# Attention into a mixture of experts: x rows transposed and stored during the first choice, state summed in PSUM

## The diff under test

Each tile's transposed x stays in SBUF, in the room of w_out for 16 tiles and in a tile of its own for 8. The transposes to rows, their copies and stores come behind attention: ten tiles before the first count, one in each of the eight rounds, three before and three after the bases; four PSUM banks and four buffers (in the room of the scores) serve them. w_out is loaded behind the first expert's weights. The factors on k and q hold the whole decay within a sequence (five tables of q in place of one, six of k), so that the state is a plain sum that PSUM holds over the tiles of a sequence; ScalarE copies it, in two copies, and the sums on VectorE and the decays on GpSimd are gone. TensorE's order within a tile is scores, gate, attend, state. The experts' choice, keys and rank of tiles 0 to 19 are made by VectorE during the last tiles. The loop over the eight rounds is written out on TensorE. Hunks of declarations alone are left out.

```diff
@@ -42,9 +42,9 @@
     by_half = np.r_[0:H:2, 1:H:2]
     decay = np.where(lag[:, None, :] >= 0, gamma[None, :, None] ** np.maximum(lag, 0)[:, None, :], 0.0) * scale
     head = 2 * np.arange(H // 2)[None, :] + (s[:, None] >= D)
-    q_decay = gamma[head][:, :, None] ** (s[None, None, :] + 1.0) * scale
-    k_decay = gamma[None, :] ** (P - 1.0 - s[:, None])
-    s_decay = gamma[head] ** P
+    chunks = P * np.arange(S // P)
+    q_decay = gamma[head][:, None, :, None] ** (chunks[None, 1:, None, None] + s - S / 2.0) * scale
+    k_decay = gamma ** (S / 2.0 - chunks[None, :, None] - s[:, None, None])
     ones = np.ones((P, 1))
     parts = {
         "ident": np.eye(P),
@@ -152,9 +151,9 @@
         k_dec = [sb_early(f"k_dec{r}", [P, 512]) for r in range(2)]
         tables = sb_early("tables", [P, n_tables])
         state = [sb_early(f"state{r}", [P, PAIRS, P]) for r in range(2)]
-        state_dec = sb_early("state_dec", [P, PAIRS, P])
-        x_T = [sb_early(f"x_T{r}", [P, DM]) for r in range(2)]
-        x_out = [sb_early(f"x_out{r}", [P, DM]) for r in range(2)]
+        x_late = sb_early("x_late", [P, TILES - N2, DM])
+        x_T = [w_out_raw[:, n, :] if n < N2 else x_late[:, n - N2, :] for n in range(TILES)]
+        x_out = [scores[r // 2][:, 512 * (r % 2):512 * (r % 2) + 512] for r in range(4)]
         x_parts = [[sb_early(f"x_part{r}{z}", [P, KT, P], BF16) for z in "hml"] for r in range(2)]
         w_gate_hm = sb_early("w_gate_hm", [P, KT, 2 * E], BF16)
         w_gate_l = sb_early("w_gate_l", [P, KT, E], BF16)
@@ -331,6 +325,7 @@
             def load_kv(n):
 
                 wait(sp, av_done, n - 2)
+                wait(sp, st_done, states(n - 2))
                 then_plain(sp)
                 sp.dma_start(kv_in[n % 3].rearrange("p a c -> p (a c)"), kv[n]).then_inc(kv_ld[n % 3], 16)
 
@@ -349,9 +344,6 @@
                     sp.dma_start(w_gate_sb[:, :, :], w_gate.rearrange("(k p) e -> p k e", p=P)).then_inc(gate_ld, 16)
                 if feature_tile(n) is not None:
                     load_w_in(feature_tile(n))
-            for f in range(N2):
-                sp.dma_start(w_out_raw[:, f, :], w_out[f * P:f * P + P, :]).then_inc(wres_ld, 16)
-
             def load_expert(s):
 
                 sp.wait_ge(e_ok, s + 1)
@@ -374,6 +366,9 @@
 
             sp.wait_ge(lg_done, TILES)
             load_expert(0)
+            sp.wait_ge(tr_done, N2)
+            for f in range(N2):
+                sp.dma_start(w_out_raw[:, f, :], w_out[f * P:f * P + P, :]).then_inc(wres_ld, 16)
             with sp.Fori(0, E - 1) as j:
                 sp.wait_ge(wa_lo, j * N1 + N1)
                 sp.wait_ge(wb_lo, j * STEPS + N1)
@@ -408,7 +403,8 @@
                 v_in = kv_in[n % 3][:, 1, :]
                 for h in range(H):
                     c = slice(D * h, D * h + D)
-                    last = mm(bank[5][half(h), D * (h // 2):D * (h // 2) + D], k_dec[n % 2][:, c], v_in[:, c], start=True, stop=True)
+                    last = mm(bank[5][half(h), D * (h // 2):D * (h // 2) + D], k_dec[n % 2][:, c], v_in[:, c],
+                              start=(opens(n) and h < 2), stop=True, skip_group_check=True)
                 last.then_inc(st_done, 1)
 
             def attend(n):
@@ -434,15 +430,14 @@
             def transpose_x(n):
 
                 pe.wait_ge(xt_sb, n + 1)
-                wait(pe, lg_ev, n)
+                wait(pe, x_ev, n - 3)
                 for j in range(KT):
-                    last = nc.tensor.transpose(bank[6][:, P * j:P * j + P], x_T[n % 2][:, P * j:P * j + P], const("ident"))
+                    last = nc.tensor.transpose(bank[n % 4][:, P * j:P * j + P], x_T[n][:, P * j:P * j + P], const("ident"))
                 last.then_inc(tr_done, 1)
 
             def gate(n):
 
-                if n < TILES - 1:
-                    pe.wait_ge(x_ev, n + 1)
+                wait(pe, lg_ev, n if n < TILES - 1 else 0)
                 high, middle, low = x_parts[n % 2]
                 for part, have in ((high, xt_h), (middle, xt_m)):
                     pe.wait_ge(have, n + 1)
@@ -468,21 +463,23 @@
             pe.wait_ge(init_ok, 1)
             warm_up(3)
             score(0)
-            for n in range(TILES + 1):
-                if n == 2:
-                    pe.wait_ge(c_ld, 16)
-                if n >= 2:
-                    transpose_x(n - 2)
+            for n in range(TILES):
                 if n < TILES - 1:
                     score(n + 1)
-                if n < TILES and goes_on(n):
-                    add_state(n)
+                if n == 2:
+                    pe.wait_ge(gate_ok, 1)
                 if n >= 2:
                     gate(n - 2)
-                if n < TILES:
-                    attend(n)
-            transpose_x(TILES - 1)
+                attend(n)
+                if goes_on(n):
+                    add_state(n)
+            pe.wait_ge(c_ld, 16)
+            gate(TILES - 2)
+            for n in range(0, 4):
+                transpose_x(n)
             gate(TILES - 1)
+            for n in range(4, 10):
+                transpose_x(n)
 
             def count(n):
                 pe.wait_ge(mask_half_ok, n + 1)
@@ -628,16 +625,21 @@
                         up(g + STEPS + i, i, j + 1)
                     down(g + STEPS - 2 + i, STEPS - 2 + i, i)
 
-            pe.wait_ge(init_ok, 2)
-            pe.wait_ge(x_ev, TILES)
-            with pe.Fori(0, DIGITS) as n:
+            pe.wait_ge(lg_ev, TILES - 1)
+            for n in range(DIGITS):
                 count(n)
                 spread(n)
+                transpose_x(10 + n)
             totals(0)
+            for n in range(18, 21):
+                transpose_x(n)
             bases(0)
+            for n in range(21, TILES):
+                transpose_x(n)
             for m in range(GROUPS):
                 index_group(0, m)
             keep_clock(7)
+            pe.wait_ge(x_ev, TILES)
             for j in range(KT):
                 transpose_slot(0, 16 * TB, j)
             pe.wait_ge(win_lo, N2)
@@ -661,8 +663,14 @@
 
             def keep_xT(n):
 
-                wait(act, tr_done, n - 1)
-                copy(x_T[n % 2][:, :], xT_bank(n)[:, :]).then_inc(xt_sb, 1)
+                copy(x_T[n], xT_bank(n)[:, :]).then_inc(xt_sb, 1)
+
+            def keep_state(n):
+
+                act.wait_ge(st_done, states(n + 1))
+                for z in (slice(0, D), slice(D, P)):
+                    last = copy(state[(n + 1) % 2][z, :, z], bank[5][z, 0:PAIRS * D].rearrange("p (j d) -> p j d", j=PAIRS))
+                last.then_inc(state_ok, 1)
 
             def round_middle(n):
 
@@ -672,32 +680,34 @@
             def evacuate_x(n):
 
                 act.wait_ge(tr_done, n + 1)
-                wait(act, x_st[n % 2], 16 * (n // 2))
-                copy(x_out[n % 2][:, :], bank[6][:, :]).then_inc(x_ev, 1)
+                wait(act, x_st[n % 4], 16 * (n // 4))
+                copy(x_out[n % 4], bank[n % 4][:, :]).then_inc(x_ev, 1)
 
             def store_x(n):
 
                 act.wait_ge(x_ev, n + 1)
-                act.dma_start(x_rows[n * P:n * P + P, :], x_out[n % 2][:, :]).then_inc(x_st[n % 2], 16)
+                act.dma_start(x_rows[n * P:n * P + P, :], x_out[n % 4]).then_inc(x_st[n % 4], 16)
 
             def split_w_in(f):
 
                 act.wait_ge(win_ld[f % 2], 16 * (f // 2 + 1))
                 copy(w_in_s[0][:, :, f * P:f * P + P], w_in_raw[f % 2][:, :, :]).then_inc(win_hi, 1)
 
+            act.wait_ge(init_ok, 1)
             for n in range(TILES + 1):
                 if n >= 1:
                     round_high(n - 1)
+                    if goes_on(n - 1):
+                        keep_state(n - 1)
                     keep_xT(n - 1)
-                if n >= 2:
-                    evacuate_x(n - 2)
-                if n >= 1:
+                    if n == TILES:
+                        evacuate_x(0)
                     round_middle(n - 1)
-                if n >= 2:
-                    store_x(n - 2)
                 if n < TILES and feature_tile(n) is not None:
                     split_w_in(feature_tile(n))
-            evacuate_x(TILES - 1)
+            for n in range(1, TILES):
+                evacuate_x(n)
+                store_x(n - 1)
             store_x(TILES - 1)
 
             def split_a(g, i, slot):
@@ -715,6 +725,8 @@
                     act.wait_ge(w2_ld, 16 * (slot + 1))
                 if i == N1 // 2:
                     act.wait_ge(w2_rest_ld, 16)
+                if i == N1:
+                    act.wait_ge(wres_ld, 16 * N2)
                 raw = w2_raw[:, i, :] if i < N1 else w_out_raw[:, i - N1, :]
                 copy(wb[i % 2][0][:, :], raw).then_inc(wb_hi, 1)
 
@@ -829,49 +840,7 @@
                     vec.tensor_tensor(scores[n % 2][:, at], bank[2 * (n % 2) + z][:, :], table("decay")[:, at],
                                       ALU.mult).then_inc(masked, 1)
 
-            def next_state(n):
-
```

(118 more changed lines are left out.)

## What the kernel has to compute

```python
# q, k, v: [4, 8, 768, 64]
for t in range(S):
    state = gamma * state + einsum('bhd,bhe->bhde', k[:, :, t], v[:, :, t])
    y[:, :, t] = scale * einsum('bhd,bhde->bhe', q[:, :, t], state)
x = y.transpose(0, 2, 1, 3).reshape(3072, 512)
logits = x @ w_gate                         # 8 experts
for idx in argsort(-logits.flatten()):      # token, expert by falling logit
    ...                                     # taken if the token is free and the expert has < 384
out[mask] = relu(x[mask] @ w1[e]) @ w2[e]   # for each expert
h = out @ w_in                              # 512 x 2048
return where(h > 0, h, exp(min(h, 0)) - 1) @ w_out
```

## Where the time went without the edit

| what | before |
|---|---|
| median of 3 runs | 1048.31 us |
| profiled execution, its own time | 1048.63 us |
| its span in the trace | 1046.8 us |
| last matmul of attention ends | 118.96 us |
| last masks of the first choice begin | 129.11 us |
| indices of the first expert begin | 155.56 us |
| first expert's first matmul begins | 165.19 us |
| TensorE busy over the span | 1005.2 us (96%) |

### Profiler output for the unedited kernel

How to read it: one execution, slowest core, us unless ns; L and a number is a source line. 1 busy time by engine, 2 the same in 40 slices (tenths; PEclk the granted TensorE clock), 3 DMA queues, 4 the chain that set the end, 5 groups by cost and what they waited for, 6 DMA issues and landing times. The chain is left out here.

```text
span 1046.8 us, 19670 instructions
## 1 busy us (share of the span) xinstructions
PE 1005.2 (96%) x6876; PEld 884.1 (84%) x6876; DVE 630.9 (60%) x1624; ACT 505.5 (48%) x1025; POOL 389.7 (37%) x316
## 2 busy tenths in 40 slices
PE   8999639999999999999999999999999999999996
PEld 6888537888888888889888988888888888899995
DVE  5777666577556755676557655765567556852321
ACT  3555303365526563556345644555365526563653
POOL 5777303134422433243423342344234422434233
PEclk9999859999999999999999999999999999999998
DMA  8999723041002300050004100410031001300000
GB/s 315 327 327 334 271 80 111 2 157 35 31 0 78 112 0 30 2 188 0 30 0 160 30 30 0 160 30 30 0 137 53 20 10 54 137 0 31 1 1 31
DMA packets 32757, 87.53 MB, mean 84 GB/s; under 512 B 3280, under 2 KB 3408, under 8 KB 32720
## 3 DMA queue, kind: packets, MB, share of 16 engines
q1 hardware_dynamic: 25424, 68.16, 18.5%
q0 software_dynamic: 3840, 12.59, 3.7%
q10 hardware_dynamic: 3456, 6.29, 1.6%
HBM read 74.44 MB, written 12.58 MB: 83 GB/s over the span
## 5 line engine op out<-in xcount | busy, mean ns | idle before, releaser
L559 PE MATMUL bank<-sb_yTh,sb_w_in_h 128*128 128x384 f32 x512 | 177.1, 346 | 0.0
L1241 POOL TENSOR_TENSOR sb_wb0l<-sb_w_out_raw,sb_wb0h 128x512 fp32r<-128x512 f32 x64 | 89.8, 1403 | 222.6 <-ACT sb_wb0h L654 222.6
L561 PE MATMUL bank<-sb_yTh,sb_w_in_l 128*128 128x384 f32 x512 | 172.2, 336 | 0.0
L560 PE MATMUL bank<-sb_yTl,sb_w_in_h 128*128 128x384 f32 x512 | 171.9, 336 | 0.0
L1241 POOL TENSOR_TENSOR sb_wb1l<-sb_w_out_raw,sb_wb1h 128x512 fp32r<-128x512 f32 x64 | 87.7, 1371 | 144.1 <-ACT sb_wb1h L654 144.0
L1057 DVE SCALAR_TENSOR_TENSOR bank<-bank,sb_h_pos 128x384 f32<-128x384 f32 x128 | 72.2, 564 | 96.1 <-ACT bank L740 93.5
L736 ACT ACTIVATE sb_h_neg<-bank 128x384 f32<-128x384 f32 x128 | 62.7, 490 | 79.4 <-PE bank L561 78.2
L559 PEld LDWEIGHTS bank<-sb_yTh,sb_w_in_h 128*128 128x128 f32 x512 | 96.3, 188 | 3.3
L560 PEld LDWEIGHTS bank<-sb_yTl,sb_w_in_h 128*128 128x128 f32 x512 | 96.3, 188 | 2.4
L561 PEld LDWEIGHTS bank<-sb_yTh,sb_w_in_l 128*128 128x128 f32 x512 | 96.1, 188 | 0.0
L1241 POOL TENSOR_TENSOR sb_wb1l<-sb_w_raw,sb_wb1h 128x512 fp32r<-128x512 f32 x32 | 41.1, 1284 | 105.5 <-ACT sb_wb1h L654 105.5
(11 more groups left out here) (256 smaller groups left out, 2642.1 us busy)
## 6 DMA issues: line engine op xcount, KB each, us to landing
sb_w_raw<-in_moe_w SPq DMA_DIRECT2D x14, 2048.0 KB, 10.9
sb_qk_in<-in_qk SPq DMA_DIRECT2D x24, 512.0 KB, 6.7
sb_kv_in<-in_kv SPq DMA_DIRECT2D x24, 512.0 KB, 5.8
x_rows<-sb_x_out ACTq DMA_DIRECT2D x24, 256.0 KB, 6.4
sb_w_in_raw<-in_w_in SPq DMA_DIRECT2D x16, 256.0 KB, 6.2
sb_w_out_raw<-in_w_out SPq DMA_DIRECT2D x16, 256.0 KB, 7.0
sb_w_raw<-in_moe_w SPq DMA_DIRECT2D x4, 1024.0 KB, 6.2
sb_tables<-in_consts SPq DMA_DIRECT2D x1, 774.0 KB, 5.2
```

The lines of the kernel that those rows point to most:

```text
L559: mm(o, high[:, j, :], a[0][:, j, :], start=(j == 0), stop=False)
L560: mm(o, high[:, j, :], a[1][:, j, :], start=False, stop=False)
L561: last = mm(o, low[:, j, :], a[0][:, j, :], start=False, stop=(j == KT - 1))
L1241: gp.tensor_tensor(wb[i % 2][1][:, :], raw, wb[i % 2][0][:, :].bitcast(F32), ALU.subtract).then_inc(wb_lo, 1)
```

## A guess before measuring

TensorE was taken to bound attention, with the DMA engines close behind. Terms 14 + 1 - 1.5 - 1 + 2 summed to some 15 us less: 1033 us, range 1026 to 1040.

## On the chip

The kernel now needs 3.9% more time.

The changed kernel takes 1089.61 us (median of 4 runs, 1088.08 to 1091.45) against 1048.2 us for the kernel before (4 runs): 1.039 times the time before, 95% interval 1.038 to 1.040. The forecast was 1033 us. The profiled execution took 1088.08 us, its span is 1086.3 us.

A forecast was written before the change was run, and what follows sets the result against it.

The forecast's parts named there:

- the experts stay as they are: Eight experts after the gather: the prediction gave them no term, so no change in their time was counted.
- The forecast's own way to a slower kernel: Transfers hold attention's tile near 4.5 us and 24 late copies and stores stretch the choice by 10 us: 1055 us.
- Attention was to give back 17 us: Attention: a tile falls from 4.62 to 3.9 us, so 24 tiles give back 17 us.
- the larger tables: Start of attention: tables the first scores wait for grow by 1.04 MB, costing 3 us; net gain 14.
- The size of a tile's TensorE work: Attention: without transposes and two gaps, about 3.8 us of TensorE are left per tile; 3.9 us taken.
- The last stores were to hold the gather for 1 us: After the choice: the last stores meet the first expert's weights and may hold the gather for 1 us.
- the early keys: Behind attention: keys of 20 tiles are made early, worth some 2.5 us, of which 1 us stays.
- the first ten transposes: Behind attention: they stand ahead of the first count, about 1 us a tile; 1 us of the keys' gain stays.
- Eight rounds were to lose 1.5 us: Choice: a transposed tile costs 1.09 us against 0.93 us of TensorE idle per round; eight rounds lose about 1.5 us.
- The clock was to rise: From 125 to 155 us: the half clock may rise as TensorE has more to do, giving back 1 to 4 us; 2 summed.

## Looking back

### Why the forecast was wrong

**The main cause: VectorE's loop over the experts came to lie badly in its program.** The change removes instructions of VectorE ahead of that loop (the state's sums among them), so the loop began 56 instructions earlier, at number 316 in place of 372. The loop runs seven times, so it is branched back to six times, and at each of these VectorE now stood still for 2.4 and 2.1 us at the loop's head, 27.2 us in all, with nothing in the profile that it waited for. TensorE sat idle for about 3.5 us each time (21.0 us in all) and ran at 1.2 GHz for some 3 us behind it, and the experts took 917.0 us in place of 881.6: 35.4 of the 39.5 us by which the span grew. Four semaphore increments without any use, put ahead of the loop, removed every one of these waits and brought the kernel from 1089.6 to 1054.3 us; the same four behind the loop left the waits and 1084.9 us. The kernel before, with 200 such increments, which put its loop 256 instructions behind the bad place, got the same waits at the same two instructions and took 1090.8 us; these two are one run each. So the place is the cause, and neither the moved buffers nor the late loads are.

That the waits are for code is read from the queue of instructions: 42 to 44 packets in the kernels with these waits, 12 or 13 in those without. They come at the waits: in the changed kernel one packet falls into each of the two waits of the pass looked at, and from 300 to 900 us the three kernels with the waits have 25 packets each, while the kernel before and the one with four increments ahead have none. The Trainium skill, Runtime: NRT & Kernel Launch, section Instruction fetch mechanics, says that most engines hold two blocks of 256 instructions each, fetched in sequence, and that a branch back to a block no longer held stalls. The runs agree: by these figures, as an estimate, a loop of 309 instructions that begins just ahead of a block's end would touch three blocks and find the first of them gone at each branch back, and the second wait comes two instructions behind the first, where the next block would begin. Starts at 316 and 572, which are 256 apart, stall, and starts at 320 and 372 do not; where a block ends and how large it is, no run here measures beyond that.

**The step that failed first: that the experts stay as they are.** The forecast summed attention, the choice and the gather to 15 us less, 1033 us, and gave the remaining 880 us no term and no reason for that. They took 35.4 us more. Nothing in the profile of before showed the risk as a wait. It could be seen only as a property of the program: a long loop, and fewer instructions ahead of it. With the waits gone the kernel still took 6 us more than before (1054.3 against 1048.0 timed beside it) in place of 15 less, so the terms below failed as well. The forecast's own way to a slower kernel, 1055 us by transfers that hold a tile near 4.5 us and a choice 10 us longer, comes close to 1054.3 by luck: a tile later took 3.95 us with the same transfers, and the stretch from attention's end to the first indices became 2.1 us shorter.

**Attention was to give back 17 us, less 3 for the larger tables; it gave 1.2.** The size of a tile's TensorE work was right: 3.9 us were forecast, and once the order of waits was mended a tile took 3.95 us on the mean (from the third tile, 23.88 us, to the last, 106.90, in 21 steps). What failed is the step to a tile's time: the forecast took it as enough that VectorE and ScalarE are busy for less than a tile's time, and it did not look at GpSimd at all. In the changed kernel TensorE waited 7.7 us in eight places for q's decay on GpSimd, which stood in GpSimd's program behind the split of w_in (1.27 us), which waited for ScalarE's copy of w_in, which stood behind the rounding of the tile before. With this chain in program order a tile took 4.26 us on the mean (27.21 to 116.64 us in 21 steps; 4.58 before), which is 6.7 us less over 21 steps. The start took 5.5 of these back: the third tile's scores met v at 27.21 us in place of 21.69. The next tile's q and k came 2.9 us later (12.80 against 9.93 us), close to the 3 us that the larger tables were to cost, ScalarE's function table loaded at 16.5 us in the path of the first tile (1.28 us) where it had loaded at 0.74 us, and TensorE, idle in between, ran the next matmuls at the lower clock. With w_in's split moved behind the next tile's decays and the table loaded early, the kernel took 1042.5 us against 1054.3: 11.8 us less. That is 5.5 us under the kernel before, where attention alone was to bring 14.

**The last stores were to hold the gather for 1 us; it was 7.** The mechanism was named, and its size was wrong. The first expert's weights, 2 MB, were issued ahead of the last stores, a buffer came free 3.9 us late for it, the last two stores were issued at 153.5 us, and the gather began 8.2 us behind its indices in place of 1.2. With the weights held until the stores were done the gather began after 1.2 us, but its rows then came in beside the weights and took 9.8 us to be used in place of 6.4, and the kernel took 1050.9 us against 1054.3: 3.4 us came back and not 7.

**The choice and the clock.** Between attention and the choice the early keys were to bring 2.5 us and the first ten transposes to take 1.5 of them; the last masks began 7.9 us behind attention's end (125.58 us) in place of 10.2, so 2.3 us came back. Eight rounds were to lose 1.5 us; a round took 2.18 us against 2.13, some 0.4 us in all. The clock was to rise since TensorE has more to do, worth 2 us; it stayed at 1.2 GHz from 135 to 145 us with TensorE busy for 8.34 of 10 us, and TensorE then idled for 7.7 us for the gather and began the experts at the lower clock. Nothing of these 2 us came back.

### What to carry to other kernels

Where an engine runs a long loop, any edit that changes the number of instructions ahead of it can change its time, here by 35 us; look in the trace after for waits on nothing at the loop's head and count the packets of the instruction queue, before the edit itself is blamed or praised. If they appear, move the loop by a few idle instructions. And an engine that is busy for less than a tile's time can still hold a tile up: when the bound engine gets faster, follow the chain of waits in program order through the others, not their sums.

### What the hardware showed that was not expected

- Four instructions that do nothing were worth 35.3 us of 1089.6 us (two medians).
- A stall of VectorE of 4.5 us cost TensorE 5.3: from the first matmul of one step of the experts to that of the next passed 10.28 us (285.91 to 296.19) in place of 5.02 (285.80 to 290.82) with the stall gone. Of this 3.5 us are idle time, and the rest is the slower clock behind it, 0.53 us for a matmul of 0.33. Six such stalls make some 32 of the 35.4 us; the others were not traced.
- The first table load of ScalarE moved from 0.74 to 16.49 us when a second wait was put ahead of its first copy. There it waited for TensorE's first tile. With a one-element copy right behind the first wait it was back at 0.75 us.
